# High and low halves of x interleaved in one tile, and shifted start addresses for the turned hidden tiles

## The edit

`xT_hi` and `xT_lo` become the even and odd elements of one tile, `xT_pair`. Each column of 128 elements, which was contiguous (512 bytes), is now read and written with a step of two elements (8 bytes) across 1,024 bytes. Fillers of 4, 8, 16 and 20 words move the starts of `hT_hi`, `hT_lo`, `last_hT_hi`, `last_hT_lo`, `f_hT_hi`, `f_hT_lo` and what lies behind them. The number of instructions, their order and their waits stay as written.

```diff
-            xT_hi = sb("xT_hi", [P, KD, P], F32R, where=room)
-            xT_lo = sb("xT_lo", [P, KD, P], F32R, where=room)
+            xT_pair = sb("xT_pair", [P, KD, P, 2], F32R, where=room)
+            xT_hi, xT_lo = (xT_pair[:, :, :, part] for part in range(2))
             h_row = sb("h_row", [P, F], where=room)
+            sb("ahead_of_hT_hi", [P, 4], where=room)
             hT_hi = sb("hT_hi", [P, KF, P], F32R, where=room)
+            sb("ahead_of_hT_lo", [P, 8], where=room)
             hT_lo = sb("hT_lo", [P, KF, P], F32R, where=room)
             last_hT_hi = sb("last_hT_hi", [P, KF, P], F32R, where=room)
             last_hT_lo = sb("last_hT_lo", [P, KF, P], F32R, where=room)
             sb("under_f_hT", [P, KF * P], where=room)
+            sb("ahead_of_y_row", [P, 20], where=room)
             y_row = sb("y_row", [P, DM], where=room)
...
             f_h = sb("f_h", [P, 2, GT], where=room)
+            sb("ahead_of_f_hT_hi", [P, 16], where=room)
             f_hT_hi = sb("f_hT_hi", [P, 2, GT], F32R, where=room)
+            sb("ahead_of_f_hT_lo", [P, 16], where=room)
             f_hT_lo = sb("f_hT_lo", [P, 2, GT], F32R, where=room)
             f_y = sb("f_y", [P, 2, DM], where=room)
```

## The program it belongs to

```python
# experts: top two of eight for each token
h = np.maximum(x[mask] @ w1[e], 0.0)
out[mask] += top2_w[mask, k, None] * (h @ w2[e])
# dense layer, d_ff = 2048
h = x @ w_in
g = np.maximum(0.01 * h, h)
return (g @ w_out).astype(np.float32)
```

## The kernel as it stood

| what | value |
|---|---|
| median of 3 runs | 777.61 us (777.21 to 778.67) |
| span of the profiled execution | 774.9 us |
| TensorE matmul (PE) busy | 752.8 us, 97% |
| TensorE weight load (PEld) busy | 617.3 us, 80% |
| VectorE (DVE) busy | 262.4 us, 34% |
| ScalarE (ACT) busy | 230.2 us, 30% |
| GpSimd (POOL) busy | 368.9 us, 48% |
| granted TensorE clock, 20 to 770 us | 1.00 in every stretch read |
| share of PE in the chain that ended last | 90% |

### One profiled run, no edit

How to read it: one execution, slowest core, us unless ns; L and a number is a source line. 1 busy time by engine, 2 the same in 40 slices (tenths; PEclk the granted TensorE clock), 3 DMA queues, 4 the chain that set the end, 5 groups by cost and what they waited for, 6 DMA issues and landing times.

```text
span 774.9 us, 13108 instructions
## 1 busy us (share of the span) xinstructions
PE 752.8 (97%) x4507; PEld 617.3 (80%) x4508; DVE 262.4 (34%) x457; ACT 230.2 (30%) x384; POOL 368.9 (48%) x313
## 2 busy tenths in 40 slices
PE   7789899999999999999999999999999999999998
PEld 6666757878888888888888888888888888888886
DVE  2878671212121222212222121255343334332223
ACT  4677762121212222121221212144222222221221
POOL 6279827469787787879388843710100000000000
PEclk9999999999999999999999999999999999999999
DMA  9899646993544526262554512271111001010001
GB/s 177 182 224 236 230 169 190 320 343 125 189 136 114 214 79 217 95 203 95 176 165 171 182 51 73 77 247 38 41 43 45 37 11 44 0 55 0 0 1 54
DMA packets 77041, 97.74 MB, mean 126 GB/s; under 512 B 45768, under 2 KB 49008, under 8 KB 76976
## 3 DMA queue, kind: packets, MB, share of 16 engines
q1 hardware_dynamic: 58832, 45.52, 21.1%
q0 software_dynamic: 12464, 43.79, 17.5%
q10 hardware_dynamic: 5712, 7.99, 2.8%
HBM read 75.43 MB, written 23.59 MB: 128 GB/s over the span
## 4 chain that ended last, share of the span: by engine, by line
PE 90%; DVE 4%; ACT 2%; DMA 2%; issue 1%; ACTq 1%; POOL 0%; SPq 0%; DVEq 0%; POOLq 0%
PE p L1435 43%; PE p L1540 6%; PE p L1542 6%; PE p L1541 6%; PE p L1555 6%; PE p L1557 5%; PE p L1556 5%; PE p L1427 3%; PE p L1422 2%; DMA v_win<-in_v 2%; ACT scores L668 1%; PE p L1243 1%; DVE scores L881 1%; PE p L1264 1%; PE p L1212 1%
## 5 line engine op out<-in xcount | busy, mean ns | idle before, releaser
L565 POOL TENSOR_TENSOR w_lo<-stage,w_hi 128x1024 fp32r<-128x1024 f32 x56 | 134.1, 2395 | 4.7
L1435 PE MATMUL p<-w_hi,hT_hi 128*128 x240 | 96.5, 402 | 0.0
L1435 PE MATMUL p<-w_hi,xT_hi 128*128 x240 | 96.0, 400 | 0.3 <-DVE xT_lo L1076 0.3
L654 POOL DMA_INDIRECT y_pick<-y_by_tile,slots x20 | 19.2, 959 | 157.4 <-PE p L1527 132.4
L1435 PE MATMUL p<-w_lo,hT_hi 128*128 x240 | 93.9, 391 | 0.0
L1435 PE MATMUL p<-w_lo,xT_hi 128*128 x240 | 93.6, 390 | 0.0
L1435 PE MATMUL p<-w_hi,xT_lo 128*128 x240 | 93.5, 390 | 0.0
L1435 PE MATMUL p<-w_hi,hT_lo 128*128 x240 | 93.5, 390 | 0.0
L1540 PE MATMUL p<-f_xT_hi,w_hi 128*128 (+2 forms) x200 | 77.2, 386 | 0.8 <-DVE f_xT_lo L1120 0.8
L801 ACT CAST hT_hi<-p 128x1024 fp32r<-128x1024 f32 x30 | 30.5, 1016 | 155.5 <-PE p L1427 155.5
L1541 PE MATMUL p<-f_xT_lo,w_hi 128*128 (+2 forms) x200 | 76.2, 381 | 0.0
(11 more groups left out here) (231 smaller groups left out, 1281.8 us busy)
## 6 DMA issues: line engine op xcount, KB each, us to landing
stage<-in_moe_w POOLq DMA_DIRECT2D x48, 512.0 KB, 4.5
w_land<-in_moe_w SPq DMA_DIRECT2D x16, 512.0 KB, 5.2
y_by_tile<-y_row ACTq DMA_DIRECT2D x29, 256.0 KB, 2.3
x_by_tile<-x_ring SPq DMA_DIRECT2D x28, 256.0 KB, 5.5
x_row<-x_by_tile SPq DMA_DIRECT2D x28, 256.0 KB, 3.5
v_win<-in_v SPq DMA_DIRECT2D x8, 384.0 KB, 5.9
x_tokens<-x_out SPq DMA_DIRECT2D x12, 256.0 KB, 5.6
out<-f_y SPq DMA_DIRECT2D x9, 256.0 KB, 2.0
```

The source lines that it names most:

```text
L565: pool.tensor_tensor(w_lo[:, par, cols], stage[:, c % STAGES, :], w_hi[:, par, cols].bitcast(F32), ALU.subtract).then_inc(lo_split, 1)
L1435: last = nc.tensor.matmul(bank, a, w, start=(c == 0 and i == 0), stop=(c == left_hi.shape[1] - 1 and i == 2))
```

## Forecast, written ahead of the run

TensorE was taken to bound the kernel through the distance between matmul starts. The likeliest terms summed to zero, with a small part of at most 15 us gain possible: 777.0 us predicted, range 765 to 785 us.

## Measured

Run time went up by 1.2%.

The changed kernel takes 787.89 us (median of 4 runs, 786.81 to 790.41) against 778.14 us before (777.21 to 779.24): a ratio of 1.0123, 95% interval 1.0095 to 1.0151, or about 9.7 us more. The range of the prediction ended at 785.

A forecast was written before the change was run, and what follows sets the result against it.

The forecast's parts named there:

- the layout can act only through the distance between matmul starts: Whole expert loop: TensorE waits only 0.3 us for xT_lo, so copies under about twice their present length cost nothing.
- a weight load with a step of 8 bytes stays hidden: Loads of interleaved x: the 188 ns load lies inside the 227 ns matmul distance, so the step adds zero.
- The row taken as evidence: Profile row of a half-width load, columns 48 bytes apart: 175 ns, claimed no longer than a contiguous load.
- moved starts can only free cycles or do nothing: Matmuls with h and f_hT stationary: shifted starts might free up to 13 ns each, likeliest zero.
- up to 15 us of gain: Upper limit if 744 matmuls with h and 384 with f_hT stationary each saved 13 ns; a small part expected, if any.
- 32 cycles of each matmul as not streaming: Every 512-column matmul: 0.227 us is 544 cycles at 2.4 GHz, leaving about 32 cycles, 13 ns, not streaming.
- The strongest way to the other side: Interleaved x touches twice the bytes, 32 cycles become 64: 744 matmuls pay 13 ns more, 10 us, giving 787 us.

## Review

### Why the prediction was wrong

**That the layout can act only through the distance between matmul starts: right.** The prediction said that ScalarE's and VectorE's copies of the turned x have room and that TensorE's spacing alone decides. VectorE's copy takes 692 ns instead of 691 and ScalarE's 610 instead of 580, TensorE waits 0.4 us for them in the whole kernel, and the matmul distances account for the loss.

**That a weight load with a step of 8 bytes stays hidden because 188 ns fit into 227 ns, so that the interleaving costs nothing: wrong, and this is the step that failed first.** The load's record grew only to 193 ns and still lies inside the distance, but the distance grew from 0.2267 to 0.2333 us, 16 cycles. With the interleaving alone the kernel took 781.88 us against 778.03. Fitting in is not the same as costing nothing: with nothing changed but where the loads read and the copies write, the stream beside the loads became slower. It is not the copies' step: with contiguous copies and the low part of x merely 4 bytes later, the half tile with x stationary took 6.47 us against 6.33, as with the interleaving. The row taken as evidence, a load of half-width numbers 48 bytes apart in 175 ns, gave the length of the record and not what the load costs its neighbour.

**That moved starts can only free cycles or do nothing: wrong, and worth about as much.** The prediction counted up to 15 us of gain for h and f_hT and no loss (with 384 matmuls for f_hT, where the profile has three groups of 192, so 576). With the starts of hT moved alone the kernel took 780.23 us, with those of f_hT moved alone 781.02, both against 778.03. The prediction took 32 cycles of each matmul as not streaming and allowed that a shift might free some. No layout tried did: 0.2267 us is the fastest steady distance in all of them, also with the operands of all these products moved by 64 bytes together.

**The strongest way to the other side** (interleaved x pays 13 ns on 744 matmuls, 787 us) came within 1 us of the measured 787.89 us, and by luck: it had the time and not the cause. Interleaved x pays 6.6 ns on these matmuls, 744 x 6.6 = 4.9 us, half of its 10 us. The other half came from the moved starts, which that sentence did not have.

**The main cause, outright.** The change takes the stationary operands of some 2,060 matmuls (744 with x, 744 with h, 576 with f_hT) out of the arrangement against the streaming operand in which a 512-column fp32r matmul starts every 0.2267 us. The expert tile grows from 12.26 to 12.48 us, 31 times, and the dense second product by 0.06 us per twelve matmuls, 48 times: 6.8 + 2.9 = 9.7 us, the difference of the medians (9.3 us in the profiled executions, from the fourth expert tile on). Kernels with the interleaving alone, the starts of hT alone and the starts of f_hT alone give +0.50, +0.23 and +0.30%. That it is the relation of the two operands is shown by two kernels in which both parts of f_hT begin at +64 (bytes behind a multiple of 512). With the weights left at +0 the twelve matmuls took 2.80 us, and with the weights at +64 too they took 2.72 us, as before. This pair stands for one distance, 64 bytes, and one of the two was run once.

Of the mechanism only this is shown: a relative start of 32, 64 or 128 bytes of both parts costs, so does one of 4 bytes of the low part alone, one of 256 is free (5.91 us for the half tile with h stationary, 5.93 before), and a step of 8 bytes costs although the starts match (6.48 us for the half with x, 6.33 before). The cost with x stationary is the same 0.14 to 0.16 us per 24 matmuls in all three ways of disturbing it (interleaved in one tile, a step in two tiles, the low part 4 bytes off). That two reads of the same memory collide fits this, but no run looks inside. The Trainium skill says in "TensorE: Matmul & The Clock Gate", section "Step-by-step: what each phase is for", that loading the next tile's weights doesn't take read bandwidth from the running matmul, since each has its own port; the runs agree with the overlap (a load of 193 ns inside a distance of 233) and speak against the independence, for the distance follows where one operand lies against the other (2.80 against 2.72 us per twelve). The Trainium skill says in "SBUF — State Buffer", section "Door 1: The DMA port swizzle", that two hits in each 16-byte line reach full bandwidth. A step of 8 bytes makes two such hits in fp32, and here it costs 6.6 ns per matmul beside a stream; the measurement decides.

### What to carry to other kernels

Where TensorE sets the time, its instructions are back to back and the weight loads overlap the streams, a change of layout is priced by the distance between matmul starts, not by the length of a load. Keep stationary operands contiguous and starting in the same place as the streaming ones against multiples of 512 bytes: this is the arrangement that was free here (an offset of 256 was free too, in the one case tried, and most other offsets were not tried). Check fillers in the memory map, since the allocator rounds them up to 32 bytes. When a pure layout change is forecast, give the loss the same room as the gain: at a steady distance that never varies in the trace, the layout may already be at its best.

### What the runs showed of the hardware that was not expected

- Placement alone is worth 3% of a matmul: with f_hT contiguous and at +64 against the weights, twelve took 2.80 us instead of 2.72, 0.2333 us each instead of 0.2267, at a granted clock of 1.00.
- With the low part of x alone beginning 4 bytes later, the half tile took 6.47 us against 6.33, as much as with the step of 8 bytes.
- A disturbed stream goes on slowly for some matmuls. With both parts of f_hT at +128, or both at +64, the twelve following matmuls whose operands had not moved took 2.75 us instead of 2.72; at +64 the first six took 1.39 us and the last six 1.36. The kernel before has something like it after its transposes: seventeen matmuls in 3.90 us there, where 0.2267 us each would make 3.85. Why is open.
- The record of a weight load grew by 5 ns with the step and by 1 ns at most with a moved start, while both lengthened the distance.
